# Attention, a top-2 expert layer and a feed-forward layer on one core: the stage joints reworked, and the experts' weights rounded by ScalarE

## The edit

It has eleven parts.

1. **End of attention.** The last head's product goes to `psM` with an `oT` of its own (`av_bank`, `oT(hd)`), so that `back` and `normalise` of head 14 stand after the product of head 15. `attention_over` waits for `s_norm` last.
2. **Idle POOL.** Chunks 4 to 7 of block 0 are split during the last pair of attention and no longer after it; `stack` puts the pairs elsewhere in `W` for that, and SP stages chunks 6 and 7 ahead of the store of `x_sb`.
3. **Router.** Three banks for the transposes (`router_bank`); PE waits for the router's weights only at the first `router_logits`; ACT copies the logits of a group one tile later.
4. **Running sum.** The eleven matmuls of the ranks go; the count matmul is summed along the tiles by one scan on DVE (`upto`) and added to a triangle matmul of -1 (`rank`). `chosen` and `placed` are each one operation and not two.
5. **Two halves of the token list.** The 32 columns that always run (`SURE`) come first and release POOL; the 28 others (`MAYBE`) follow.
6. **First gather.** Each of the four transfers has a semaphore; PE transposes a row block as it lands, into four banks (`x_bank`), and the first `hidden_up` waits chunk by chunk. Ahead of it PE waits for the second half of the list and reads `used`; DVE, ACT and POOL read `used` early as well.
7. **`transpose_x` one step earlier**, in steps 2 to 5, with `high_x` and `low_x`.
8. **The weights' high part by ScalarE** (`high_w`), for blocks 1 to 7: one chunk at the end of each step of the tile before. POOL only subtracts. Blocks 0, 8 and 9 stay as they were.
9. **Order of the chunks** 0 to 7 in every block.
10. **Second joint.** The last tile's four output blocks are transposed into four banks (`rows_bank`).
11. ACT loads the table of Sigmoid right after the last Exp.

In the cut diff, "..." marks what is left out.

```diff
@@ -195,13 +198,21 @@
...
         def stack(slot, which):
-            n = slot * 4 + which
-            room = BLOCK // 2 // S
-            zone, n = (n // room, n % room) if n < 2 * room else (2, n - 2 * room)
-            at = (BLOCK // 2, BLOCK + BLOCK // 2, 2 * BLOCK)[zone] + n * S
+            if slot < 2:
+                at = BLOCK // 2 + slot * BLOCK + which * S
+            else:
+                n = (slot - 2) * 4 + which
+                at = 2 * BLOCK + n * S if n < 6 else 2 * BLOCK + (n + 2 * NT) * S
...
+        def router_bank(T):
+            return (psT[:, 0], psT[:, 1], psM[:])[T % 3]
...
+        s_x0 = [sem(f"s_x0{j}") for j in range(JB)]
...
+        def x_bank(t, c):
+            return y_bank[c] if t == 0 else psT[:, 0]
+
+        def rows_bank(t, j):
+            return psT[:, 1] if t < E - 1 else (psT[:, 1], psT[:, 0], *h_bank)[j]
...
-        order = [(b, c) for b in range(2) for c in range(8)]
-        order += [(b, c) for b in range(2, E + 1) for c in LATER]
-        order += [(E + 1, c) for c in range(8)]
+        order = [(b, c) for b in range(E + 2) for c in range(8)]
...
-            eng.wait_ge(s_norm, HEADS)
...
+            eng.wait_ge(s_norm, HEADS)
...
+            for c in range(6, 8):
+                stage_chunk(0, c)
...
-                nc.gpsimd.tensor_tensor(W[:, at:at + CH], staged[:, n % 2], ones_col[:].to_broadcast([P, CH]), ALU.mult).then_inc(s_whi, 1)
+                if block in (0, E, E + 1):
+                    nc.gpsimd.tensor_tensor(W[:, at:at + CH], staged[:, n % 2], ones_col[:].to_broadcast([P, CH]), ALU.mult).then_inc(s_whi, 1)
...
+            pool.wait_ge(s_S, PS * (PAIRS - 1))
+            for c in range(4, 8):
+                split_chunk(0, c)
...
-            for c in range(4, 8):
-                split_chunk(0, c)
...
+                    landed = s_xg[t % 2] if t else s_x0[j]
...
+            used = pool.value_load(table[0:1, E - 1:E], min_val=E, max_val=TILES)
             for c in range(8):
                 split_chunk(1, c)
                 if c == 0:
                     gather_x(1)
             for t in range(2, E):
...
+            pool.wait_ge(s_table, 2)
...
-                    at_least(pe, s_norm, hd)
+                    if hd < HEADS - 1:
+                        at_least(pe, s_norm, hd)
+                    else:
+                        pe.wait_ge(s_ud, UNITS * PAIRS)
...
-            back(HEADS - 2)
             for part in range(CHUNKS):
                 weighted(HEADS - 1, part)
+            back(HEADS - 2)
...
-            pe.wait_ge(s_wparts, 2)
...
+                pe.wait_ge(s_wparts, 2)
...
-                if T >= 2:
-                    pe.wait_ge(s_rod, T - 1)
+                if T >= 3:
+                    pe.wait_ge(s_rod, T - 2)
...
-            nc.tensor.matmul(ranks, tri[:], either[:], start=True, stop=False)
-            for T in range(TT - 1):
-                n = TT - 1 - T
-                last = nc.tensor.matmul(ranks[:, T + 1:TT], one[:], either[:, T:T + 1, :].to_broadcast([P, n, E]),
-                                        start=False, stop=T == TT - 2)
-            last.then_inc(s_rank, 1)
+            flat = either[:].rearrange("p e t -> p (e t)")
+            nc.tensor.matmul(psS[:, 1, 1, 0:TT * E], one[:], flat, start=True, stop=True).then_inc(s_count, 1)
+            nc.tensor.matmul(psM[:, 0:TT * E], tri[:], flat, start=True, stop=True).then_inc(s_rank, 1)
...
-                last = nc.tensor.matmul(psM[0:PB, 256:256 + COLS], row_hot[:, j], tile_hot[:, j], start=j == 0, stop=j == 2 * TT - 1)
+                last = nc.tensor.matmul(psM[0:PB, 256:256 + SURE.stop], row_hot[:, j], tile_hot[:, j, SURE], start=j == 0, stop=j == 2 * TT - 1)
             last.then_inc(s_index, 1)
+            pe.wait_ge(s_hot, 6)
+            for j in range(2 * TT):
+                last = nc.tensor.matmul(psM[0:PB, 256 + MAYBE.start:256 + COLS], row_hot[:, j], tile_hot[:, j, MAYBE], start=j == 0, stop=j == 2 * TT - 1)
+            last.then_inc(s_index, 1)
...
+                if c or t > 1:
+                    at_least(pe, s_xlo, DC * t + c)
...
+                    if t == 0 and f == 0:
+                        pe.wait_ge(s_xhi, c + 1)
+                        pe.wait_ge(s_xlo, c + 1)
...
+                    pe.wait_ge(s_xlo, DC)
...
+                if t < E - 1 or j == 0:
+                    at_least(pe, s_yba, (n + 1) // 2)
+                    at_least(pe, s_ybd, n // 2)
...
-                    if joined and 3 <= f < 3 + DC:
-                        transpose_x(t + 1, f - 3)
+                    if joined and 2 <= f < 2 + DC:
+                        transpose_x(t + 1, f - 2)
...
-            pe.wait_ge(s_table, 1)
-            for c in range(DC):
-                transpose_x(0, c)
+            pe.wait_ge(s_table, 2)
+            used = pe.value_load(table[0:1, E - 1:E], min_val=E, max_val=TILES)
+            for j in range(JB):
+                pe.wait_ge(s_x0[j], 16)
+                for c in range(DC):
+                    mm = nc.tensor.transpose(y_bank[c][:, j * PB:(j + 1) * PB], xg[:, 0, j, c * P:(c + 1) * P], ident[0:PB, 0:PB])
+                    if j == JB - 1:
+                        mm.then_inc(s_xT, 1)
...
-            link(V.tensor_reduce(count_f[:], psS[:, 1, 1, 0:TT * E].rearrange("p (t e) -> p e t", e=E), AX_X, ALU.add))
-            link(V.tensor_tensor(beyond[:], count_f[:, :, None].to_broadcast([P, E, OVER]),
+            link(V.tensor_tensor_scan(upto[:].rearrange("p e t -> p (e t)"), going[:].rearrange("p e t -> p (e t)"),
+                                      psS[:, 1, 1, 0:TT * E], 0.0, ALU.mult, ALU.add))
+            link(V.tensor_tensor(beyond[:], upto[:, :, TT - 1:TT].to_broadcast([P, E, OVER]),
                                  limits[:, None, :].to_broadcast([P, E, OVER]), ALU.is_gt))
-            link(V.tensor_reduce(tiles_f[:], beyond[:], AX_X, ALU.add))
-            link(V.tensor_tensor_scan(end_f[:], one_f[:, 0:E], tiles_f[:], 0.0, ALU.mult, ALU.add))
-            link(V.tensor_tensor(base_f[:, 0], end_f[:], tiles_f[:], ALU.subtract))
-            link(V.scalar_tensor_tensor(base_f[:, 1], base_f[:, 0], float(TM), first_over[:], ALU.mult, ALU.add))
+            link(V.tensor_reduce(tiles_f[:, 1:E + 1], beyond[:], AX_X, ALU.add))
             dve.wait_ge(s_rank, 1)
-            ranks = psM[:, 0:TT * E].rearrange("p (t e) -> p t e", e=E)
-            link(V.scalar_tensor_tensor(spilled[:], ranks, float(TM), base_f[:, 1:2].to_broadcast([P, TT, E]), ALU.is_ge, ALU.mult))
-            link(V.tensor_tensor(place[:], ranks, spilled[:], ALU.add))
-            for k_ in range(2):
-                link(V.tensor_tensor(placed[:, k_], chosen[:, k_], place[:], ALU.mult))
+            V.tensor_tensor(rank[:].rearrange("p e t -> p (e t)"), psM[:, 0:TT * E], upto[:].rearrange("p e t -> p (e t)"),
+                            ALU.add).then_inc(s_route, 1)
+            linked[0] += 1
+            link(V.tensor_tensor_scan(end_f[:], one_f[:, 0:E + 1], tiles_f[:], 0.0, ALU.mult, ALU.add))
+            link(V.scalar_tensor_tensor(base_f[:], end_f[:, 0:E], float(TM), first_over[:], ALU.mult, ALU.add))
+            link(V.scalar_tensor_tensor(spilled[:], rank[:], float(TM), base_f[:, :, None].to_broadcast([P, E, TT]), ALU.is_ge, ALU.mult))
+            link(V.tensor_tensor(place[:], rank[:], spilled[:], ALU.add))
+            link(V.tensor_tensor(placed[:], chosen[:], place[:].rearrange("p e t -> p t e")[:, None].to_broadcast([P, 2, TT, E]), ALU.mult))
...
+            def columns_of(cols):
+
+                n = cols.stop - cols.start
+                V.tensor_tensor(tile_is[:, :, cols], iota_round[:, None, cols].to_broadcast([P, 2 * TT, n]),
+                                slot_c[:, 0, :, None].to_broadcast([P, 2 * TT, n]), ALU.is_equal).then_inc(s_route, 1)
+                linked[0] += 1
...
+            columns_of(SURE)
             hot(0)
-            dve.wait_ge(s_route, linked[0])
-            V.tensor_tensor(tile_hot.rearrange("p (k t) n -> p k t n", k=2), tile_is.bitcast(F32).rearrange("p (k t) n -> p k t n", k=2),
-                            token[:, None, :, None].to_broadcast([P, 2, TT, COLS]), ALU.mult).then_inc(s_hot, 1)
+            tokens_of(SURE)
...
-            V.tensor_copy(gather_i[:], psM[0:PB, 256:256 + COLS]).then_inc(s_table, 1)
+            V.tensor_copy(gather_i[:, SURE], psM[0:PB, 256:256 + SURE.stop]).then_inc(s_table, 1)
+            columns_of(MAYBE)
+            tokens_of(MAYBE)
+            dve.wait_ge(s_index, 2)
+            V.tensor_copy(gather_i[:, MAYBE], psM[0:PB, 256 + MAYBE.start:256 + COLS]).then_inc(s_table, 1)
...
-                    if joined and 3 <= f < 3 + DC:
-                        low_x(t + 1, f - 3)
+                    if joined and 2 <= f < 2 + DC:
+                        low_x(t + 1, f - 2)
...
-            logit_after = [GT * g + GT for g in range(GROUPS - 1)]
+            logit_after = [GT * g + GT + 1 for g in range(GROUPS - 1)]
...
```

(11 more changed lines are left out.)

114 lines of the change are left out of this document (63 added, 51 removed).

## The computation

```python
# attention, per head
mask = q_bucket[:, :, :, None] == k_bucket[:, :, None, :]
scores = np.where(mask, scale * np.matmul(q, k.transpose(0, 1, 3, 2)), -1000000000.0)
attn = softmax(scores); out = np.matmul(attn, v)
# experts: x 1536x512, w_gate and w_noise 512x8, w1 8x512x1024, w2 8x1024x512
noisy_logits = x @ w_gate + np.log1p(np.exp(x @ w_noise)) * noise
top2 = np.argpartition(-noisy_logits, 2, axis=1)[:, :2]
out[mask] += top2_w[mask, k, None] * (np.maximum(x[mask] @ w1[e], 0.0) @ w2[e])
# feed-forward: w_in 512x2048, w_out 2048x512
h = x @ w_in
out = (h * (1.0 / (1.0 + np.exp(-1.702 * h)))) @ w_out
```

## Baseline

| | us |
|---|---|
| median of 3 runs | 1000.86 |
| lowest, highest | 1000.44, 1003.67 |
| the profiled execution, its own time | 1001.94 |
| span of its trace | 1000.1 |
| PE busy | 888.9 (89%) |
| POOL busy | 418.7 (42%) |
| DVE busy, ACT busy | 395.5 (40%), 351.3 (35%) |

### Its profile

The page is one execution under the profiler, slowest core; times in us unless marked ns, Lnnn a source line. Parts: engine busy times, 40 slices in busy tenths (PEclk is TensorE's granted clock), DMA queues, the critical chain, the costliest instruction groups (busy, mean ns, idle before and its releaser), DMA issues.

```text
span 1000.1 us, 13285 instructions
## 1 busy us (share of the span) xinstructions
PE 888.9 (89%) x4897; PEld 772.2 (77%) x4897; DVE 395.5 (40%) x745; ACT 351.3 (35%) x631; POOL 418.7 (42%) x251
## 2 busy tenths in 40 slices
PE   3799999999987359999999999997499999999997
PEld 3566666666654359999999999996389999999996
DVE  4577767776643611222222222221343333333222
ACT  1576676667663111121212211211222232333222
POOL 1222010000007099999999999982891010000000
PEclk8799999999998669999999999999599999999999
DMA  7445643553204044455455564443431101000000
GB/s 160 114 112 139 164 95 84 149 143 84 91 1 132 20 128 140 144 170 175 154 173 167 153 207 134 159 155 96 127 106 55 41 22 41 31 0 0 32 1 32
DMA packets 66777, 103.34 MB, mean 103 GB/s; under 512 B 31676, under 2 KB 33724, under 8 KB 66716
## 3 DMA queue, kind: packets, MB, share of 16 engines
q1 hardware_dynamic: 55216, 76.65, 26.9%
q0 software_dynamic: 4480, 13.11, 4.4%
q10 hardware_dynamic: 7020, 12.78, 3.9%
HBM read 64.57 MB, written 19.07 MB: 84 GB/s over the span
## 4 chain that ended last, share of the span: by engine, by line
PE 82%; DVE 7%; issue 3%; ACT 3%; DMA 2%; SPq 2%; POOL 1%; ACTq 0%; DVEq 0%; POOLq 0%
PE psS L726 15%; PE psS L816 14%; PE psS L831 9%; PE psS L743 7%; PE psV L622 7%; PE psT L611 5%; PE psS L600 5%; PE psV L831 5%; PE psV L743 4%; PE psM L743 4%; DVE W L885 2%; PE psM L587 2%; PE psT L755 2%; PE psT L709 1%; ACT probT L1173 1%
## 5 line engine op out<-in xcount | busy, mean ns | idle before, releaser
L455 POOL TENSOR_TENSOR W<-staged,ones_col 128x1024 fp32r<-128x1024 f32 x80 | 152.0, 1900 | 116.8 <-DMA staged<-in_moe_w 99.7
L457 POOL TENSOR_TENSOR W<-staged,W 128x1024 fp32r<-128x1024 f32 x80 | 191.9, 2398 | 6.3
L726 PE MATMUL psS<-xT_hi,W 128*128 128x416 f32 x512 | 143.7, 362 | 10.2 <-ACT xT_hi L1219 10.2
L816 PE MATMUL psS<-x2T_hi,W 128*128 (+1 forms) x512 | 134.5, 344 | 1.6 <-DVE x2T_lo L1113 1.6
L891 DVE TENSOR_REDUCE neg_max<-psS 128x1 f32<-128x768 f32 x96 | 91.6, 954 | 49.8 <-PE psS L600 48.9
L1164 ACT ACTIVATE prob<-psS,exp_arg 128x768 f32<-128x768 f32 x96 | 95.7, 996 | 33.8 <-DVE exp_arg L894 33.8
L1053 DVE SCALAR_TENSOR_TENSOR hT_lo<-psS,hT_hi 128x416 fp32r<-128x416 f32 x64 | 37.9, 591 | 167.3 <-ACT hT_hi L1225 167.3
L600 PE MATMUL psS<-W 128*128 128x384 f32 x384 | 94.4, 369 | 10.6 <-DMA W<-k_hi 8.9
L726 PEld LDWEIGHTS psS<-xT_hi,W 128*128 128x128 f32 x512 | 93.2, 190 | 12.7 <-ACT xT_hi L1219 11.7
L816 PEld LDWEIGHTS psS<-x2T_hi,W 128*128 128x128 f32 x512 | 95.0, 192 | 6.8 <-issue 2.0
L1173 ACT ACTIVATE probT<-psT 128x768 f32<-128x768 f32 x96 | 78.1, 814 | 61.5 <-PE psT L611 59.7
(11 more groups left out here) (183 smaller groups left out, 1330.4 us busy)
## 6 DMA issues: line engine op xcount, KB each, us to landing
staged<-in_moe_w SPq DMA_DIRECT2D x64, 512.0 KB
ys_dram<-x_sb ACTq DMA_DIRECT2D x60, 208.0 KB
W<-q_hi SPq DMA_DIRECT2D x32, 192.0 KB, 3.4
W<-k_hi SPq DMA_DIRECT2D x32, 192.0 KB, 3.7
staged<-in_moe_w_in SPq DMA_DIRECT2D x8, 512.0 KB
staged<-in_moe_w_out SPq DMA_DIRECT2D x8, 512.0 KB
q_raw<-in_q SPq DMA_DIRECT2D x16, 192.0 KB, 4.0
k_raw<-in_k SPq DMA_DIRECT2D x16, 192.0 KB, 3.7
```

Of the source, the lines that this page charges most:

```text
L455: nc.gpsimd.tensor_tensor(W[:, at:at + CH], staged[:, n % 2], ones_col[:].to_broadcast([P, CH]), ALU.mult).then_inc(s_whi, 1)
L457: nc.gpsimd.tensor_tensor(W[:, at + BLOCK:at + BLOCK + CH], staged[:, n % 2], W[:, at:at + CH].bitcast(F32), ALU.subtract).then_inc(s_spli ...
L726: mm = nc.tensor.matmul(psS[:, 0, f % 2, 0:TM], W[:, at:at + P], x[:, t % 2, c], start=c == 0 and n == 0, stop=c == DC - 1 and n == 2)
L816: mm = nc.tensor.matmul(psS[:, 0, f % 2, 0:GN], W[:, at:at + P], x[:, bass.ds(buf + c * GN, GN)], start=c == 0 and n == 0, stop=c == DC - ...
```

## On the chip

New time over old: 0.977, so faster.

The changed kernel takes **978.46 us** as a median (977.86 to 981.12), the kernel before beside it 1001.87: a ratio of 0.977, with a 95% interval of 0.9745 to 0.9796. The forecast was 976.0, with a range of 971 to 984. The profiled execution took 978.34 us with a span of 976.6, 23.6 less than the profiled one of before, where the sum had 24.9. The other half of the 2.5 us between forecast and median is the step from profile to median: the forecast took 1.08 off for it, and this time the profiled run lies at the median.

What follows compares the result with a forecast made beforehand. PE bounds the expert tiles but for a gap at each boundary; in the joints PE, ACT and DVE take turns. Terms sum to -24.9 us from 1001.94: 977.0 profiled, 976.0 as a median, range 971 to 984.

Steps and rivals of the forecast that it cites:

- End of attention: Last head's product to first router transpose: product starts at once, -1.9 us; PE no longer waits for router weights, -1.0.
- Router: Router products: three banks shorten the way to the first, -1.2 us; later logits copies cost +1.0; -0.2 (-1.2 to +0.5).
- Routing: Token list: merged operation pairs -0.3 us, ranks without eleven matmuls -1.0, smaller `tile_is` and `tile_hot` -1.5; 24 matmuls left at 4.38.
- third rival: More is gained: the 24 matmuls shrink with their columns and PE gets its clock back sooner: 972 us, chance 0.11.
- First gather: From the token list to the first expert product: transposes follow landing transfers, product starts at G + 11.1, not G + 17.5; -6.4 us.
- A new wait: Tile 0: `gather_x(1)` stands on POOL behind chunk 0's subtraction and lands late for PE; +0.6 us (0 to +2.5).
- Boundaries: Expert tile boundaries: earlier token transposes remove PE's idle 1.28 us and slow restart, seven times; -10.7 us (-9 to -10.8).
- Weights on ACT: Expert tiles: 56 weight copies on ACT cost nothing unless transfers get long (PE stall from 5.3 us); 0 (to +8).
- Four chunks in the last pair: Last attention pair: four POOL splits meet six `exp_arg` on DVE, but two steps of lookahead swallow it; +0.4 us (0 to +6.4).
- The equal pairs: Attention: the pair with a split lasts 33.78 us, the one without 33.75, taken as evidence that lookahead hides the splits.
- The second rival: Attention pays: four splits in a row use up the lookahead and `exp_arg` comes onto the path: 982 us, chance 0.11.
- Second joint: After the last expert tile: four banks shorten 6.3 us from first output transpose to last store; -2.9 us (-2 to -3.3).

Runs made afterwards that it cites:

- the second profile: The changed kernel, unedited, profiled a second time: first expert product 6.32 us, tiles 316.29 us; its last attention product starts at 297.86 in the span.
- w_out held: Changed kernel with SP loading w_out's second chunk only after all stores of the experts' rows landed: 7.84 us from tile 7's end to the last landing.
- combined: Changed kernel with block 0's splits behind attention, logits copied earlier, POOL making both chunk parts, and tile 1's gather ahead of POOL's first split: 975.15 us, ratio 0.9733.

## Looking back

### Why the prediction was right, and where not

The time lies 2.5 us above the forecast and inside the narrow range of 974 to 979.5; the sum was 1.3 off. That is partly luck: 1.0 us came from the start of the trace, where nothing was changed, and the rest is the balance of larger misses on both sides.

- **End of attention** (-2.9 for both terms): -3.2. Right.
- **Router** (-0.2): -1.9, outside its -1.2 to +0.5. The way to the first product is 1.25 shorter, for -1.2 forecast, but only 0.9 of that is the third bank (4.21 us from the first transpose with the router undone, 3.33 now); the rest is clock. The logits cost 0.5 in the trace and 0.8 by the run that undid them, for +1.0. The failed step is that the product was costed at its duration of before. That row, 2.77 us beside 1.5 for the later ones, carried a halved clock, and idle time that the prediction's own terms removed, at the end of attention and ahead of the router, was what halved it.
- **Routing** (-0.3, -1.0, -1.5): the merged pairs brought nothing that the chain shows (the stretch from the router's last product to `either` lasts 8.0 us in both); the ranks -0.99; the halves -1.4. The 24 matmuls took 4.36 us with 32 columns and 4.35 with 28, after 4.38 with 60: leaving them at 4.38 was right. Of the third rival's two reasons the shrinking matmuls fall; the clock that comes back sooner was real, in the router.
- **First gather** (-6.4): -6.3. Right, each step.
- **A new wait** (+0.6): 0.4, by the path described.
- **Boundaries** (-10.7): 7 x 1.43 = -10.0 by the tile's period, and -9.8 when undone. Right in the step, a little large in size. The stage as a whole has 0.7 less, from the first product of tile 0 at half clock, for which the sum had no term; by the second profile (6.32 us, as before) that 0.7 is not the change's.
- **Weights on ACT** (0): confirmed from both sides in the tiles. Undone, it is about 0.4 us better there; with transfers beyond 6.3 us the loop decides, as worked out. What the term left out is what a later block 8 does to the stores, below. One row was misread on the way: at 681.79, the time of the earlier trace rows, POOL was idle (from 676.4 to 685.8). The claim holds all the same, since the same operation takes 0.59 us at 657.40, where POOL works.
- **Four chunks in the last pair** (+0.4): +0.9, and 0.9 back when undone. The equal pairs of the earlier trace rows misled: one of them has one split and the other none, and neither has four in a row. The failed step was to ask only about `exp_arg`, which the lookahead does cover, and not about DVE's other SBUF operations. The second rival was right that POOL's splits would bring DVE onto the path, wrong in the operation, and six times too dear. The rule that the prediction weighed speaks of two SBUF inputs; `row_den`, held for 2.35 us, has one. For that the Trainium skill (SBUF — State Buffer, "Who interferes with whom") has a sentence of its own: a `tensor_scalar` that runs in a two-port mode takes the port that it shares with GpSimd. The row agrees in that the operation is held for as long as one of POOL's subtractions (2.36); which mode it ran in no trace here shows.
- **Second joint** (-2.9): -0.8. The banks gave their 3.1 at the issue, and 2.3 went into the landing. The failed step is the landing left at 2.79 us. The text counted POOL's work after tile 7's start, but not the loads that this work releases on SP. Whether these loads are the cause stays open. In nine profiles a load of w_out was issued within 1.8 us of the last store, and it landed in 4.5 to 5.9 us. In four (before, w_out held, POOL making both parts, combined) the nearest load was issued 4.8 to 7.6 us ahead and none until the landing, and it landed in 2.8 to 3.35. Against that stands the one store with no load near it that took 4.99. A kernel in which POOL's order alone sends the loads earlier, profiled several times, would tell; it wasn't run.

One more idea has no time: making DVE's comparisons for the second half of the list ahead of `gather_i`, which was expected to bring the first expert product 0.7 to 1.8 us forward. In that order DVE would read a bank into which PE already writes, so it can't be had as simply as that.

### What to carry to other kernels

A duration in a trace belongs to its clock: where two equal groups take 2.8 and 1.5 us, look at the granted clock and at what made PE idle ahead of it, and add to the price of an idle gap what the slow matmuls behind it cost. When work is moved to another place, list the transfers that it releases there and what lands among them, as well as every operation of an engine that it may hold up. An engine at 95% busy that nobody waits for needs no relief; undo such a part by itself before keeping it.
